# Chunk 2 moved into the first tile, and six rests of w_in made by TensorE, in a linear-attention and two-MLP kernel

### What is the reference?

```python
def _attn_ref(q, k, v, alpha):                 # (4, 8, 768, 48)
    for t in range(S):
        state = alpha[:, :, t, :, None] * state + np.einsum('bhd,bhe->bhde', k[:, :, t], v[:, :, t])
        y[:, :, t] = np.einsum('bhd,bhde->bhe', q[:, :, t], state)

def _moe_ref(x, w_in, w_out):                  # (3072, 384), (384, 2048), (2048, 384)
    h = x @ w_in
    g = h * np.tanh(softplus(h))
    return g @ w_out

def _moe2_ref(x, w_in, w_out):
    h = np.maximum(x @ w_in, 0.0)
    return h * h @ w_out

x = attn_out.transpose(0, 2, 1, 3).reshape(B * S, H * D)
return _moe2_ref(_moe_ref(x, ...), ...)
```

### What was edited?

Chunk 2 keeps its scan, its scores and its turned keys ahead of the first tile; its mask, values, state and move are laid over the steps of the first tile, as those of later chunks. The keys of chunk 3 are turned as those of later chunks. Six slices of w_in get their rest from TensorE (identity times the weights, plus minus identity times the high part, read out by ScalarE), in places where `idle` stood. Weight loads are put in the order of `PARTS`. Half of the moves of chunks 0 and 1 is issued by GpSimd. VectorE copies half of y of these chunks, which ScalarE did.

```diff
-EARLY = 3
-TURN = 4
+EARLY, AHEAD = 2, 3
+PE_RESTS = 6
+PARTS = ([(0, c) for c in range(4)] + [(1 - i, c + 4 * i) for c in range(4) for i in range(2)]
+         + [(1, c) for c in range(4, WCH)] + [(2 + i, c) for i in range(2) for c in range(WCH)])
...
# sync
             load_chunk(2)
+            load_weights(0, 2)
+            load_weights(0, 3)
             load_values(2)
             move_y(0)
-            load_weights(0, 2)
-            load_weights(0, 3)
             move_y(1)
+            load_weights(1, 0)
             load_weights(0, 4)
-            load_weights(0, 5)
-            load_weights(1, 0)
-            load_weights(1, 1)
-            move_y(2)
             load_chunk(3)
             load_values(3)
+            load_weights(1, 1)
+            load_weights(0, 5)
+            load_chunk(4)
+            load_weights(1, 2)
             load_weights(0, 6)
-            load_weights(1, 2)
+            load_weights(1, 3)
+            store_keys(3)
             load_weights(0, 7)
-            load_weights(1, 3)
-            load_chunk(4)
+            move_y(2)
+            load_keys(3)
             load_values(4)
-            load_weights(1, 4)
-            load_weights(1, 5)
             load_chunk(5)
-            load_weights(1, 6)
-            load_weights(1, 7)
+            for c in range(4, WCH):
+                load_weights(1, c)
...
# tensor
+            def rest(m):
+                pe.wait_ge(whi_ready[0], m + 1)
...
+                pe.matmul(rest_bank(m), ident[:, :], src, start=True, stop=False)
+                pe.matmul(rest_bank(m), minus, hi, start=False, stop=True).then_inc(rest_done, 1)
...
-            for s in range(EARLY):
+            for s in range(AHEAD):
                 att_scores(s)
                 att_keys(s)
-                idle(4)
-                att_values(s)
-                att_state(s)
-                if s < EARLY - 1:
-                    idle((4, 7)[s])
+                if s == 0:
+                    idle(4)
+                for m in ((), (1,), (4, 5))[s]:
+                    rest(m)
+                if s < EARLY:
+                    att_values(s)
+                    att_state(s)
+                    for m in ((0,), (2, 3))[s]:
+                        rest(m)
...
# scalar
+            def read_rest(m):
+                act.wait_ge(rest_done, m + 1)
+                act.activation(win_lo[:, :, m * P:(m + 1) * P], rest_bank(m), ACT.Copy).then_inc(rest_ready, 1)
...
# vector
             att_keep(1)
+            att_y(0)
             att_mask(1)
             att_scan(2)
+            att_y(1)
             att_decay(2)
             att_scale(2)
             att_state(1)
-            att_keep(2)
-            att_mask(2)
             att_x(0)
-            for m in range(4):
-                split_weights(0, m)
+            split_weights(0, 6)
             att_x(1)
-            att_state(2)
-            for m in range(4, 8):
-                split_weights(0, m)
+            split_weights(0, 7)
...
-                    if s >= TURN:
-                        att_turn(s)
+                    att_turn(s)
...
# gpsimd
+            def move_y(s):
+                for odd in range(2):
+                    pool.wait_ge(y_ready[odd], s + 1)
+                rows, to = slice(HP, HP + HD), 2 * HD + HD // 3
+                pool.dma_start(x_new[HD:2 * HD, s % 2, :, :], y[rows, s % 2, 0:KD * P]).then_inc(half_moved[s], Q)
+                pool.dma_start(x_new[to:to + HD // 3, s % 2, :, :], y[rows, s % 2, KD * P:W]).then_inc(half_moved[s], Q)
...
+            for s in range(EARLY):
+                move_y(s)
```

More of the change, by code:

```diff
@@ L139, in build, with rest_bank @@
         early = (Room(banks, banks[:2], bank_t[:, front], kk[:, :], qq[:, 0, :]),
-                 Room(acc_ps, acc_ps[:2], acc_ps[2][:, front], h[:, 0, :], h[:, 1, :]),
-                 Room(banks, banks[:2], bank_t[:, front], kk[:, :], qq[:, 0, :]))
+                 Room(acc_ps, acc_ps[:2], acc_ps[2][:, front], h[:, 0, :], h[:, 1, :]))
         rooms = [Room(banks, (bank_t, up_ps[1]), up_ps[0][:, front], kk[:, :], qq[:, i, :]) for i in range(2)]
+        minus = g_lo[:, GSLOT - 1, 0:P]
+        def rest_bank(m):
+            return (up_ps if m < 4 else acc_ps)[m % 2][:, 0:KD * P].rearrange("p (k f) -> p k f", k=KD)
         def room_of(s):
@@ L151, in before @@
         def before(s):
-            return (0, 0, 1)[s] if s < EARLY else s
+            return (0, 0, 1)[s] if s < AHEAD else s
         def queries_before(s):
-            return before(s) if s <= EARLY else s - 1
+            return max(s - 1, 0)
         a_loaded, k_loaded, q_loaded, v_loaded = (
@@ L164, in build @@
         y_moved = [sem(f"y_moved{i}") for i in range(2)]
+        half_moved = [sem(f"half_moved{i}") for i in range(EARLY)]
         const_set, blank_set, ones_set = sem("const_set"), sem("blank_set"), sem("ones_set")
@@ L170, in build @@
         wlo_ready = [sem("win_lo_ready"), sem("wout_lo_ready")]
+        rest_done, rest_ready = sem("rest_done"), sem("rest_ready")
         g_scanned, total_ready, inv_ready, f_scanned = (
@@ L192, in loads, with moved, wait_rests @@
             return s // 2 + 1
+        def moved(s):
+            return ((s // 2 + 1) * MOVES - MOVES // 2) * Q if s >= 0 else 0
+        def wait_rests(eng, i, slices):
+            if i == 0:
+                eng.wait_ge(rest_ready, min(slices, PE_RESTS))
+                slices -= PE_RESTS
+            wait(eng, wlo_ready[i], slices)
         def width(it):
@@ L207, in stage_slot @@
         def stage_slot(use, m):
-            return (use * WCH + m // MPC) % STAGES
+            return PARTS.index((use, m // MPC)) % STAGES
         def stage_count(use, m):
-            return (use * WCH + m // MPC) // STAGES + 1
+            return PARTS.index((use, m // MPC)) // STAGES + 1
         def w_slices(use, m):
@@ L237, in move_y @@
                     sp.wait_ge(y_ready[odd], s + 1)
-                for half in range(2):
+                for half in range(1 if s < EARLY else 2):
                     rows = slice(half * HP, half * HP + HD)
@@ L246, in store_keys @@
             def store_keys(s):
-                sp.wait_ge(kk_turned, s - TURN + 1)
-                wait(sp, kk_loaded, (s - 1 - TURN) * BLKS * Q)
+                sp.wait_ge(kk_turned, s - AHEAD + 1)
+                wait(sp, kk_loaded, (s - 1 - AHEAD) * BLKS * Q)
                 sp.dma_start(turned[s % 2, :, :, :, :, :].rearrange("i a p j b -> (i a) (p j b)"),
@@ L253, in load_keys @@
             def load_keys(s):
-                sp.wait_ge(kk_stored, (s - TURN + 1) * Q)
+                sp.wait_ge(kk_stored, (s - AHEAD + 1) * Q)
                 sp.wait_ge(inc_done, s)
@@ L260, in load_weights @@
             def load_weights(use, c):
-                j = use * WCH + c
+                j = PARTS.index((use, c))
                 if j >= STAGES:
-                    of, oc = divmod(j - STAGES, WCH)
-                    sp.wait_ge(wlo_ready[of % 2], of // 2 * MT + (oc + 1) * MPC)
+                    of, oc = PARTS[j - STAGES]
+                    wait_rests(sp, of % 2, of // 2 * MT + (oc + 1) * MPC)
                 if use % 2 == 0:
@@ L295, in _ @@
             load_chunk(2)
+            load_weights(0, 2)
+            load_weights(0, 3)
             load_values(2)
             move_y(0)
-            load_weights(0, 2)
-            load_weights(0, 3)
             move_y(1)
+            load_weights(1, 0)
             load_weights(0, 4)
-            load_weights(0, 5)
-            load_weights(1, 0)
-            load_weights(1, 1)
-            move_y(2)
             load_chunk(3)
             load_values(3)
+            load_weights(1, 1)
+            load_weights(0, 5)
+            load_chunk(4)
+            load_weights(1, 2)
             load_weights(0, 6)
-            load_weights(1, 2)
+            load_weights(1, 3)
+            store_keys(3)
             load_weights(0, 7)
-            load_weights(1, 3)
-            load_chunk(4)
+            move_y(2)
+            load_keys(3)
             load_values(4)
-            load_weights(1, 4)
-            load_weights(1, 5)
             load_chunk(5)
-            load_weights(1, 6)
-            load_weights(1, 7)
-            for s in range(6, CHUNKS + EARLY):
+            for c in range(4, WCH):
+                load_weights(1, c)
+            for s in range(6, CHUNKS + 3):
                 if s < CHUNKS:
@@ L323, in _ @@
                     store_keys(s - 2)
-                move_y(s - EARLY)
+                move_y(s - 3)
                 if s - 2 < CHUNKS:
@@ L392, in att_values @@
                 if s >= EARLY:
-                    pe.wait_ge(kktok_ready, TURN)
+                    pe.wait_ge(kktok_ready, AHEAD)
                     pe.wait_ge(state_ready, s)
@@ L415, in att_state @@
                 room, slot = room_of(s), s % 2
-                if s < TURN:
+                if s < AHEAD:
                     pe.wait_ge(kktok_ready, s + 1)
                 else:
```

(88 more changed lines are left out.)

### What does the profiler show before the change?

One profiled execution on the slowest core, in us unless ns is written; L12 is line 12 of the kernel. 1 busy time (PEld: TensorE's weight loads), 2 busy tenths in 40 slices (PEclk: granted clock), 3 DMA queues, 4 the chain that ended last, 5 costly groups with the idle time before them and its releaser, 6 DMA issues.

```text
span 884.4 us, 13404 instructions
## 1 busy us (share of the span) xinstructions
PE 877.2 (99%) x5306; PEld 738.2 (83%) x5306; DVE 402.6 (46%) x710; ACT 284.8 (32%) x575; POOL 2.0 (0%) x11
## 2 busy tenths in 40 slices
PE   8999999999999999999999999999999999999998
PEld 8899988888888888888888888888888888888886
DVE  7987674444555444431242454343242343333232
ACT  3643232223223222322433434332322322322332
POOL 0000000000000000000000000000000000000000
PEclk9999999999999999999999999999999999999999
DMA  7966645323333431214411300200200200000000
GB/s 228 301 178 168 154 105 142 83 78 115 84 86 98 146 91 42 78 26 130 143 37 53 107 1 1 72 0 1 72 1 1 71 1 1 37 0 1 36 1 36
DMA packets 79438, 66.47 MB, mean 75 GB/s; under 512 B 46480, under 2 KB 65168, under 8 KB 79376
## 3 DMA queue, kind: packets, MB, share of 16 engines
q1 hardware_dynamic: 79376, 65.62, 25.2%
HBM read 46.20 MB, written 14.68 MB: 69 GB/s over the span
## 4 chain that ended last, share of the span: by engine, by line
PE 97%; DVE 1%; DMA 1%; issue 0%; SPq 0%; ACT 0%; DVEq 0%
PE acc_ps L463 45%; PE up_ps L445 15%; PE up_ps L446 15%; PE up_ps L447 15%; PE bank_a L376 3%; PE bank_t L410 1%; PE bank_t L403 1%; PE up_ps L410 1%; PE up_ps L426 1%; PE up_ps L473 1%; DMA att_in<-alpha 0%; DVE win_lo L715 0%; DVE kk L623 0%; DMA x_new<-y 0%; PE bank_b L376 0%
## 5 line engine op out<-in xcount | busy, mean ns | idle before, releaser
L463 PE MATMUL acc_ps<-g_hi,wout_hi 128*128 128x512 f32 (+1 forms) x624 | 235.2, 377 | 0.6 <-DVE wout_lo L715 0.5
L445 PE MATMUL up_ps<-x_hi,win_hi 128*128 128x512 f32 (+1 forms) x624 | 232.8, 373 | 0.7 <-DVE x_lo L687 0.7
L463 PE MATMUL acc_ps<-g_hi,wout_lo 128*128 128x512 f32 (+1 forms) x624 | 232.7, 373 | 0.0
L463 PE MATMUL acc_ps<-g_lo,wout_hi 128*128 128x512 f32 (+1 forms) x624 | 232.6, 373 | 0.0
L446 PE MATMUL up_ps<-x_lo,win_hi 128*128 128x512 f32 (+1 forms) x624 | 232.6, 373 | 0.0
L447 PE MATMUL up_ps<-x_hi,win_lo 128*128 128x512 f32 (+1 forms) x624 | 232.5, 373 | 0.0
L693 DVE TENSOR_TENSOR h<-h 128x512 f32<-128x512 f32 x96 | 66.4, 692 | 243.4 <-ACT h L547 243.4
L699 DVE TENSOR_TENSOR g_lo<-h,g_hi 128x512 fp32r<-128x512 f32 (+1 forms) x208 | 133.2, 642 | 89.8 <-ACT g_hi L542 89.7
L540 ACT ACTIVATE h<-up_ps 128x512 f32<-128x512 f32 (+1 forms) x112 | 60.1, 536 | 272.2 <-PE up_ps L447 266.8
L547 ACT ACTIVATE h<-up_ps 128x512 f32<-128x512 f32 x96 | 57.4, 598 | 262.9 <-PE up_ps L447 262.9
L463 PEld LDWEIGHTS acc_ps<-g_hi,wout_hi 128*128 128x128 f32 x624 | 117.4, 188 | 22.5 <-DVE wout_lo L715 1.0
(11 more groups left out here) (87 smaller groups left out, 485.6 us busy)
## 6 DMA issues: line engine op xcount, KB each, us to landing
att_in<-alpha SPq DMA_DIRECT2D x24, 258.5 KB, 3.3
att_in<-k SPq DMA_DIRECT2D x24, 256.0 KB, 4.2
att_in<-q SPq DMA_DIRECT2D x24, 256.0 KB, 4.3
stage<-w_in SPq DMA_DIRECT2D x16, 384.0 KB, 5.1
stage<-w_out SPq DMA_DIRECT2D x16, 384.0 KB, 3.3
turned_dram<-y SPq DMA_DIRECT2D x20, 256.0 KB, 4.3
kk_tok<-turned_dram SPq DMA_DIRECT2D x80, 64.0 KB, 2.8
att_in<-v SPq DMA_DIRECT2D x24, 192.0 KB, 2.9
```

The costliest lines, as they stand in the source:

```text
L445: pe.matmul(bank, win_hi[:, c, w], x_hi[:, c, cols], start=(c == 0), stop=False)
L463: last = pe.matmul(acc_ps[c][:, wide], a, b, start=(m == 0 and i == 0), stop=(m == MT - 1 and i == 2))
```

### What were the times without the change?

| | us |
|---|---|
| time, median of 3 runs | 886.09 (885.96 to 886.47) |
| the profiled execution: its own time | 886.12 |
| its span in the trace | 884.4 |
| TensorE busy in the span | 877.2 (99%) |
| VectorE busy | 402.6 (46%) |
| ScalarE busy | 284.8 (32%) |
| VectorE busy in each 5 us from 25 to 50 us | 4.41, 4.47, 5.00, 4.97, 4.48 |
| TensorE busy in the same stretches | 4.93, 4.49, 4.76, 5.00, 5.00 |
| the two mask products of one chunk on VectorE (L670, L671) | 0.69 and 0.60 |
| one split of a weight slice on VectorE (L715), mean | 0.55 |
| one issue of a move of y by the sync engine's queue | 0.52 to 0.60 |

### What happened to the run time?

Slower: a run takes 0.76% more time than it did.

| | before | after |
|---|---|---|
| time, median | 886.19 us | 892.79 us (892.42 to 893.57) |
| ratio | 1 | 1.0076, interval 1.0064 to 1.0087 |
| profiled execution: its own time | 886.12 us | 893.57 us |
| span in the trace | 884.4 us | 891.8 us |
| TensorE busy | 877.2 us | 880.9 us |

What follows compares the result with a forecast made beforehand. The prediction took TensorE to bound the kernel, with no idle time to lose from 40 us on. It summed 886.1 + 0.1 + 0.2 + 1.2 = 887.6 us, range 885.3 to 890.0.

Steps and rivals of the forecast that it cites:

- 0.2 without any working: In the sum 886.1 + 0.1 + 0.2 + 1.2: the 0.2 us term, given without a stated place.
- When the first tile begins: Start of the first tile: near 23.5 us instead of 24.67, 1.2 us earlier, after 0.8 us delay and two 0.85 us rests.
- The exchange of TensorE's work: First tile: chunk 2's values and state enter (2.0 us), chunk 3's turned keys leave (0.66 us); 0.1 us worse with equal stalls.
- The stalls of the first steps: First tile: about 1.6 us of stalls from VectorE, TensorE waiting for chunk 3's queries; most of the stall stays.
- The late load of w_out: Last four w_out loads behind chunk 2's move and chunk 3's keys: landing 51 us, wanted near 47; 1.2 us on TensorE.
- The way to be slower that was named: GpSimd's halves of the move land late and ScalarE blocks its whole queue on the weights: 889.5 us.

### Why was the prediction wrong?

The main cause: in the new order of the sync engine's queue, four weight loads of w_out stand behind a store that waits for VectorE and behind whole transfers of chunks. They are issued at 48.5 us, 0.3 us before ScalarE wants the first of them. ScalarE stands 5.0 us, TensorE idles 2.9 us, and TensorE then works at half its clock until 60.7 us. With this one load moved ahead of the store, 4.2 of the 6.6 us went (888.32 us against its before of 885.88); the same load put late into the old kernel, with nothing else of the change, cost 8.25 us.

The prediction added 1.5 us to the old time: 0.1 for an exchange of TensorE's work, nothing for the old stalls, 1.2 for the late load, and 0.2 without any working. Step by step:

- **When the first tile begins: right.** It was to start near 23.5 us, with chunk 2's scores 0.8 us later and two rests added; it started at 23.26. The scores of chunk 2 were indeed later, by 0.5 us: VectorE first stood 0.4 us for the values of chunk 1, whose y it now copies ahead of chunk 2's queries.
- **The exchange of TensorE's work: nearly right.** An earlier start by 1.2 us, chunk 2's values and state into the tile (2.0 us), chunk 3's turned keys out of it (0.66 us): 0.1 us worse. With the weight loads put in front, which leaves this exchange alone, the scores of chunk 4 came 0.45 us later than in the old kernel and the time was 886.67 us, 0.8 us slower. So the move of chunk 2 and the six rests of w_in made by TensorE brought nothing here even with the loads in front.
- **The stalls of the first steps: wrong.** The prediction took them for equal before and after, about 1.6 us, and put them down to VectorE's queries for chunk 3. In the old kernel the waits of TensorE in the first tile, up to the scores of chunk 3, are 0.52 us for a rest of w_out and only 0.24 us for these queries; another 0.73 us stands ahead of the first step. After the change they are 1.61, 0.26 and 0.24 us. The long one came because ScalarE had waited 2.56 us for a load of w_in that was issued behind chunk 3. With the loads in front it was 0.31 us, so this load cost 1.3 us that the sum had at nothing.
- **The late load of w_out: right in kind, mis-sized.** Its path was foreseen: twelve issues behind y of chunk 2, 51 us until it lands, a stop of ScalarE from about 47 us, 1.2 us of that on TensorE. It was issued at 48.5 us where the estimate makes 47.2, and landed in 5.3 us instead of the 3.3 us that are the median of the whole old kernel; ScalarE stood from 48.8 to 53.8 us. How 4 us of ScalarE were to become 1.2 us of TensorE is not worked out in the prediction; of 5.0 us TensorE lost 2.94. The load landed behind chunk 5, of which 770 KB were issued just ahead: the last transfer of chunk 5 at 52.5 us, the load at 53.8, with the DMA engines full at 350 GB/s. The Trainium skill, page "DMA: Bandwidth & Descriptors", section "Queues, rings and completion order", says that what one engine issues goes over one ring on each DMA engine and is taken up in ring order; the trace agrees, with a load that had to wait for the chunk ahead of it.
- **The clock: left out.** The sum priced a wait of TensorE at its own length. The granted clock, 1.00 in all stretches of the old kernel, was 0.50 from 55 to 60 us, after the gap of 2.94 us, and the same work took 11.8 us where it takes 9.3 us at full clock: 2.5 us more. With 13 matmuls that nobody reads in the gap, and the load as late as ever, the clock stayed at 1.00 and the kernel took 891.24 us. The Trainium skill, page "TensorE: Matmul & The Clock Gate", section "Part 1: The HAM clock gate", says that half clock is the default and activity is what lifts it; the trace agrees in that the clock fell in a gap and was back at 1.00 from 61 us on under a full TensorE. A start at half clock its rows do not show: they have 1.00 from the first microsecond.
- **The way to be slower that was named: half of it came.** It joined a late half of the move, issued by GpSimd, with a ScalarE blocked by the weights, at 889.5 us. The blocking came. GpSimd's transfers landed by 20.6 us, within 0.5 us of the sync engine's, and ScalarE then still waited for TensorE.

In sum: 0.45 us for the exchange, 1.3 us for the w_in load, 3.1 us for the gap, 2.5 us for the clock make the 7.4 us between the two profiled spans. What the forecast of 1.5 us lacked is above all the clock (2.5 us at nothing), the wait for the late load (3.1 us at 1.2) and the load of w_in (1.3 us at nothing). The w_in part is not the same in every execution: in two kernels with the same queue up to there the stall was 1.13 and 1.18 us instead of 1.61. What lifts three of ten times of the kernel with its loads in front by 1.5 us stays open.

### What carries over to other kernels?

A queue that issues in order is a schedule of its own: before a transfer that waits for an engine is put into it, look at what stands behind it and when that is wanted; loads that depend on nothing belong ahead of it. Price a load at the landing time of the stretch in which it will run, with the bytes ahead of it, and not at the kernel's median: here the median over the old kernel was 3.3 us, that of its issues from 20 to 50 us was 4.9 us, and the load took 5.3 us. And a gap of TensorE can cost twice, once as idle time and again as work at half clock: 2.9 us of waiting became 5.6 us here.

### What did the runs show of the hardware that was not expected?

A gap of 2.94 us in an otherwise full TensorE was followed by 5.7 us of work at half clock, one of 5.92 us, in the old kernel with one load put late, by a similar stretch (a loss of 2.2 us behind it). A gap of 1.61 us in the changed kernel, and one of 0.94 us in the kernel with one load moved, left the clock at 1.00. Thirteen float32 matmuls of 128 columns, 3.17 us of work without use, held it at 1.00 when they were put into the first of these gaps, with 0.58 us still idle behind them.
